# Six islands of K=64 matmuls in a prologue joined into three, with part of them in other PSUM banks

**Trace summary.** How to read it: one execution, slowest core, us unless ns; L and a number is a source line. 1 busy time by engine, 2 the same in 40 slices (tenths; PEclk the granted TensorE clock), 3 DMA queues, 4 the chain that set the end, 5 groups by cost and what they waited for, 6 DMA issues and landing times.

```text
span 1195.2 us, 17369 instructions
## 1 busy us (share of the span) xinstructions
PE 1181.5 (99%) x6244; PEld 979.8 (82%) x6244; DVE 777.5 (65%) x1042; ACT 556.5 (47%) x882; POOL 223.0 (19%) x327
## 2 busy tenths in 40 slices
PE   8999999999999999999999999999999999999998
PEld 6677777788887788988888888888888888888887
DVE  5675546375777864465589756798556994568732
ACT  6764444442332421245555456554555544554432
POOL 0000000056778899560000000000000000000000
PEclk9999999999999999999999999999999999999999
DMA  9966353557787756748676776767767667666697
GB/s 309 363 213 195 117 185 103 181 164 237 268 260 244 254 201 229 265 161 260 194 257 188 228 229 194 256 188 225 232 194 239 211 219 235 194 197 200 203 310 296
DMA packets 159532, 265.83 MB, mean 222 GB/s; under 512 B 20960, under 2 KB 47584, under 8 KB 157408
## 3 DMA queue, kind: packets, MB, share of 16 engines
q1 hardware_dynamic: 141760, 247.66, 64.5%
q10 hardware_dynamic: 17696, 17.17, 4.1%
HBM read 196.61 MB, written 68.16 MB: 222 GB/s over the span
## 4 chain that ended last, share of the span: by engine, by line
PE 90%; DVE 5%; issue 2%; ACT 1%; DMA 0%; SPq 0%; ACTq 0%; DVEq 0%
PE upper L1491 25%; PE acc L1388 13%; PE upper L1400 13%; PE acc L1507 10%; PE upper L1507 7%; PE acc L1513 5%; PE upper L1513 4%; PE acc L1373 3%; PE upper L1278 2%; PE upper L1546 2%; PE upper L1560 2%; PE upper L1410 1%; PE upper L1329 1%; PE upper L1319 1%; DVE sw L400 1%
## 5 line engine op out<-in xcount | busy, mean ns | idle before, releaser
L1491 PE MATMUL upper<-xc,ring 128*128 128x512 f32 x1344 | 306.0, 389 | 2.4 <-issue 2.0
L1491 PEld LDWEIGHTS upper<-xc,ring 128*128 128x128 f32 x1344 | 251.9, 188 | 55.0 <-issue 2.4
L1388 PE MATMUL acc<-mid,wb 128*128 128x512 f32 (+1 forms) x864 | 199.0, 379 | 0.1
L1400 PE MATMUL upper<-at,sw 128*128 128x512 f32 x768 | 192.9, 396 | 0.0
L1159 DVE SCALAR_TENSOR_TENSOR slot<-keep,slot 128x1024 fp32r<-128x1024 f32 x112 | 136.8, 1221 | 70.5 <-ACT slot L897 70.4
L1388 PEld LDWEIGHTS acc<-mid,wb 128*128 128x128 f32 x864 | 155.3, 188 | 31.7 <-issue 1.8
L897 ACT ACTIVATE slot<-keep 128x1024 fp32r<-128x1024 f32 x112 | 118.4, 1059 | 125.0 <-PE acc L1513 69.8
L1400 PEld LDWEIGHTS upper<-at,sw 128*128 128x128 f32 x768 | 140.8, 188 | 37.7 <-issue 8.2
L1507 PE MATMUL acc<-ring,slot 128*128 128x512 f32 x512 | 128.1, 392 | 0.0
L1094 DVE TENSOR_TENSOR left<-left,upper 128x512 f32<-128x512 f32 (+1 forms) x72 | 47.2, 656 | 124.3 <-PE upper L1400 112.0
L837 ACT ACTIVATE left<-upper 128x512 f32<-128x512 f32 (+1 forms) x72 | 41.2, 573 | 176.9 <-PE upper L1400 159.2
(11 more groups left out here) (138 smaller groups left out, 1473.8 us busy)
## 6 DMA issues: line engine op xcount, KB each, us to landing
ring<-combos SPq DMA_DIRECT2D x512, 256.0 KB, 2.9
combos<-comb_out SPq DMA_DIRECT2D x64, 512.0 KB, 3.2
raw<-sw_scratch SPq DMA_DIRECT2D x232, 64.0 KB, 2.3
sw_scratch<-stage_a ACTq DMA_DIRECT2D x39, 256.0 KB, 5.0
xR<-in_x SPq DMA_DIRECT2D x8, 1024.0 KB, 6.8
x_scratch<-ystage SPq DMA_DIRECT2D x8, 1024.0 KB, 4.8
xT<-in_x_t SPq DMA_DIRECT2D x7, 1024.0 KB, 7.3
sw_scratch<-stage_b ACTq DMA_DIRECT2D x25, 256.0 KB, 4.2
```

Of the source, the lines that this page charges most:

```text
L1388: last = pe.matmul(acc[:, o, 0:cols], w, r, start=m == 0 and i == 0, stop=m == MA - 1 and i == 2)
L1400: last = pe.matmul(bank, w, r, start=g == 0 and i == 0, stop=g == G - 1 and i == 2)
L1491: last = pe.matmul(bank, w, r, start=fresh and k == 0 and nth == 0, stop=k == 1 and nth == 2, skip_group_check=True)
```

**Timings so far.**

| what | value |
|---|---|
| time, median of 3 runs | 1198.5 us (1197.17 to 1200.56) |
| the profiled execution | 1197.69 us, span 1195.2 us |
| TensorE matmul busy | 1181.5 us, 99% of the span |
| VectorE busy | 777.5 us, 65% |
| ScalarE busy | 556.5 us, 47% |
| chain that ended last | PE 90%, VectorE 5%, issue 2% |
| first matmul of the prologue's folds to the first of the main part | 5.31 to 75.91 us |

**Reference program.**

```python
scores = scale * np.matmul(x, state.transpose(0, 1, 3, 2))
a = softmax(scores)                       # as exp / (sum + 1e-9)
xread = np.matmul(a, state)
scores2 = scale * np.matmul(state, x.transpose(0, 1, 3, 2))
sread = np.matmul(softmax(scores2), x)
y = concat([xread, sread], axis=2)        # (8, 8, 544, 64) -> (4352, 512)
x2 = ((y @ w1) * (y @ w2)) @ w3 @ w_out   # d_model 512, d_ff 1024
h = x2 @ w_in                             # 512 -> 2048
out = (h * clip(h + 3, 0, 6) / 6) @ w_out2
```

**Modification.**

`pieces_at` says which pieces a step does. Steps 0, 6 and 13 have none any more; steps 1, 7 and 14 do four, in one run. Of these four the second pair (2 and 3, 14 and 15, 28 and 29) is written into the banks `att`, the first into `ab`. The pair in `att` waits until the attention's earlier contents are drained (from the second join on) and for the copies of all pairs but the one just before it; the next attention step or scores on TensorE wait until that pair has been copied. ScalarE's copies and stores follow the same order: four copies, then four stores.

```diff
+        IN_ATT = (2, 14, 28)
+
+        def pieces_at(f):
+            if f in (0, 6, 13):
+                return ()
+            return range(2 * f - 2 if f in (1, 7, 14) else 2 * f, 2 * f + 2)
+
+        def piece_banks(p):
+            return att if p // 2 * 2 in IN_ATT else ab
...
                 if f == FOLDS - 1:
                     yield "scores", 1
-                    yield "piece", 2 * f
-                    yield "piece", 2 * f + 1
+                    for p in pieces_at(f):
+                        yield "piece", p
                 yield "fold", f
...
                 if f < FOLDS - 1:
-                    yield "piece", 2 * f
-                    yield "piece", 2 * f + 1
+                    for p in pieces_at(f):
+                        yield "piece", p
...
-                yield "store", 2 * f
-                yield "store", 2 * f + 1
+                for p in pieces_at(f):
+                    yield "store", p
...
-                    act.activation(stage[arg % STG], ab[:, arg % 2, :], ACT.Copy)\
+                    act.activation(stage[arg % STG], piece_banks(arg)[:, arg % 2, :], ACT.Copy)\
...
+            att_pieces = 0
             for what, arg in prologue():
+                if what in ("step", "scores") and att_pieces:
+                    pe.wait_ge(piece_copied, att_pieces)
...
                     if arg % 2 == 0:
                         pe.wait_ge(unit_lo, FIRST.index(("wp", arg // 2)) + 1)
-                        if arg >= 2:
+                        if arg in IN_ATT:
+                            for g in range(G):
+                                if arg > 2:
+                                    pe.wait_ge(drained[g], {14: 2, 28: 6}[arg])
+                            if arg > 2:
+                                pe.wait_ge(piece_copied, arg - 2)
+                            att_pieces = arg + 2
+                        elif arg >= 2:
                             pe.wait_ge(piece_copied, arg)
-                        pieces(ab, arg, (piece_done, piece_done))
+                        pieces(piece_banks(arg), arg, (piece_done, piece_done))
```

**Forecast.** TensorE, busy 99% of the span, was taken to bound the kernel. The terms, 1.9 + 0.4 + 0.9 = 3.2 us, nearly all passed on to the end, gave 1201.5 us, range 1197.5 to 1205.

**After the run.** About level: a run takes 0.26% more time than it did.

| | before | after |
|---|---|---|
| time, median of 22 runs | 1197.41 us (1193.49 to 1200.56) | 1200.03 us (1196.78 to 1203.94) |
| ratio, with 95% interval | | 1.0026 (1.0016 to 1.0035) |
| the profiled execution | 1197.69 us, span 1195.2 us | 1202.25 us, span 1200.4 us |
| TensorE matmul busy | 1181.5 us | 1183.3 us |
| ScalarE busy | 556.5 us | 557.1 us |

The kernel is slower by 0.26%, some 3.1 us by the ratio (the two medians lie 2.62 us apart). The prologue is 3.28 us longer in the traces (79.19 - 75.91), which accounts for it. The rest of the two profiled spans differs by another 1.9 us, in code that the change does not touch.

What follows compares the result with a forecast made beforehand.

Steps and rivals of the forecast that it cites:

- The gain: At the three joins: each saves a switch pair of about 0.44 us, at most 1.3 us together, 0.1% of the time.
- Step 1: At the first join: four copies and four stores delay ScalarE's units 2.0 us; fold 3 moves about 1.9 us.
- The other half of the term: At fold 1: moving pieces 0 and 1 only lengthens its wait for VectorE; their 0.7 us come later.
- Step 7: Around fold 7: the join saves a switch pair and a short wait, 1.0 us; the burst takes back about 1.4 us.
- Step 14: At fold 14: scores behind the joined pieces wait for copies, some 1.3 us less 0.44 us; summed as 0.9 us.
- All of it passed on: Behind the prologue: TensorE has no slack, so nearly all of the 3.2 us reaches the end.

**Why the prediction was right in its sum, and off in its parts.**

The change made the kernel slower by 0.26% (interval 0.16 to 0.35%), about 3.1 us. The main cause lies in what ScalarE has to do for TensorE: it copies and stores four pieces in one burst ahead of TensorE's next units, and at step 14 it must empty banks that the scores need at once. A kernel that kept all islands of TensorE single, and had only ScalarE's copies and stores by fours and the other banks, started the main part 2.56 us late, of the 3.28 us that the whole change costs in the prologue: 0.90 us of it arose up to fold 6 and 0.70 us from there to fold 13, by the burst, and 0.96 us at step 14, where the rows put it down to the banks. (Each of these starts is read from one execution of each kernel.) The joins themselves account for the other 0.72 us.

- **The gain was at most 1.3 us.** The prediction priced a pair of switches between full-array and 64-row work at 0.44 us. The traces after agree: two folds and two single islands took 2 x 3.84 us, and by the same pace a fold that follows another (2.72 us), a fold ahead of an island (2.95 us) and a joined island (1.59 us) take 7.26 us, 0.42 us less. (The Trainium skill says in "TensorEngine Tiling (Array Packing)", Key Properties, that changing the tiling mode drains TensorE. The trace agrees in so far as leaving and entering once costs these 0.42 us; that a drain is the reason is not shown by any row.) But the gain reached the end at none of the three places, because each time another engine set when TensorE could go on. Compared with the kernel that had the bursts and banks but single islands, the joins made the prologue 0.72 us longer, most of it from fold 6 to fold 8 (8.27 against 7.67 us), where fold 7 lost the island that had filled its wait.
- **Step 1, said to cost 1.9 us, cost about 1.0 us.** The mechanism held: the residue for fold 3 had ended 0.10 us before it was needed, and now came late. The size was off: four copies and four stores put the unit back by 1.42 us and not by 2.0, since the first stores are issued while the later copies run. Fold 3 thus moved by 1.38 us, and 0.36 us of this was taken up ahead of fold 5, which before had started 0.77 us after the transposes in front of it, and now started 0.42 us after them. With that join alone the main part started 1.10 us late. The other half of the term, that fold 1 loses the island that filled its wait, was real as well: with this join alone fold 2 started 0.99 us late, 0.25 us of it since fold 1 came later. The prediction was right not to add it: it runs beside ScalarE's delay, and only the later of the two counts.
- **Step 7, said to cost 0.4 us, cost 1.2 us.** The prediction set a gain of 1.0 us, for a switch pair and a short wait, against 1.4 us for the burst. The gain did not come: from fold 6 to fold 8 the change was even (8.27 against 8.30 us). The switch pair and the 0.56 us wait of fold 8 were saved, but fold 7, whose residue was ready no earlier without the island in front, waited 0.73 us instead and so started 3.73 us after fold 6, where a fold that follows another at once starts after 2.72. That wait of fold 8 was also gone in the kernel with single islands, so it was ScalarE's order that took it away and not the join. The loss came two folds later and by a way that the prediction had not named. Four stores in a row hold four of the five stage buffers at once, and the copy of piece 17 waited 2.22 us for the store of piece 12; the units queued behind that copy made fold 10 late by 1.2 us more. With nine stage buffers that wait was gone, fold 10 started 1.25 us earlier, and so did the main part (1.28 us).
- **Step 14, said to cost 0.9 us, cost 1.1 us.** The scores use the banks of the added pair and waited 1.46 us for four copies, of which each takes 0.5 us in a row; the prediction had 1.3. With this join alone the stretch from fold 13 to the main part was 1.11 us longer, and in the whole change 1.09. The banks cost this, rather than the burst or the join: with single islands ScalarE had copied the first pair and stood idle for 0.47 us before the second pair was there, the scores still waited 1.17 us for its two copies, and the stretch was 0.96 us longer. The rows show this much; what other banks for that pair would save was not run.
- **All of it passed on.** The prediction held that TensorE had no slack behind the prologue. The prologue's 3.28 us and the measured 3.1 us (1.9 to 4.2 us) agree. That the predicted 3.2 us was met is in good part luck: the term of step 1 was 0.9 us too large and that of step 7 0.8 us too small. The predicted 1201.5 us lies above the measured 1200.03 because it was counted from 1198.5 us, the median of the first three executions before; the median of 22 is 1197.41 us.
- **What the delay hangs on** was shown by order: with single islands and ScalarE copying by fours, but rounding the next units before it issues the four stores, and with nine buffers, fold 3 started 0.75 us earlier and without a wait, and the main part 0.48 us late instead of 2.56. Fold 13 then came 0.48 us earlier than before the change, so that all of what was left arose at step 14. Whether this order under the joined islands would make the change pay was not run. Going by the traces, little could be gained: the waits for the units at folds 1 and 7 and for the copies at step 14 would stay.

**What to carry to other kernels.**

Before work on the busiest engine is gathered to save its switches, look at who serves it in that place: a helper engine that works through its queue in order, busy half of the time on average, can have 0.1 us of slack where it matters, and a burst there can cost more than the switches save (here 1.6 us against at most 1.3). Look also at who needs the banks next: results parked in the banks of the following work make that work wait for their copies. Put what the busiest engine waits for ahead of stores in that queue, and count the staging buffers for the burst, with the landing time that the trace shows in that stretch. And work that fills a wait is free where it stands; to move it out of the wait is to pay for it.

**What was not expected of the hardware.**

- Store issues on ScalarE's queue ran beside its copies and roundings where such work stood ahead of them. With the units first, four issues of 0.40 to 0.57 us each went out between 16.72 and 18.85 us while copies and roundings ran without a gap; with the stores first, the last store was issued only behind the fourth copy (17.63 against its end at 17.54 us in the kernel after), and ScalarE idled 0.74 us (single islands) or 0.87 us (joined) before the next unit. (The Trainium skill, "Advanced Engine Details and Errata", Engine Queue Depths, lists a queue depth of 8 for ScalarE on trn2. The overlap would fit activations that wait in such a queue while stores are issued; neither the queue nor its depth is shown by any run here.)
- A store of 256 KB issued around the second join landed late: in the kernel after, from 36 to 52 us, the median from issue to landing was 5.4 us for one stage tile and 7.4 us for the other, against 4.4 and 4.3 us over the whole kernel. (Before the change they were 7.2 and 7.5 us in the same stretch, so this is not the change's doing.) The five buffers were enough for pairs of stores at that pace, and too few for fours.
